# Sources of all sorted rows from one-hot matmuls instead of a table in device memory, and routed groups of 256 rows instead of 384

## The edit

It does two things, and both need the other's code.

1. The table `source_of_place` is gone, with its zeroing, the 20 scatters, the reading back in the loop and the waits for them. At the start of `routed`, 20 more one-hot matmuls give the sources of all tiles after the first four, from the same `hotp`. For that `hotp`, `tile_of` (the tile of each token) and `tokb` now outlive `attention` (`hotp` lies in `dense_raw`, from which zeros are stored to `y_sorted` early in `attention`, so DVE waits for those stores). In the loop POOL copies the group's two columns of `idx` to a small tile `now` and fetches by it. The place within the tile is now made by a shift and an and of the integer place.
2. `attention` and `routed` take groups of `RG` = 256 rows (`RT` = 2 tiles). The maximum number of groups rises from 13 to 16. `dense` keeps 384. With the routing above the number of groups executed is 1 + 5 + 5 = 11.

```diff
+    RG = 256
+    RT = RG // P
+    MAXG = N // RG + E - 1
+    TILES = MAXG * RT
...
-    src_dram = dram("source_of_place", ((MAXG + 1) * G, 1), I32)
...
-            for m in range(FT):
-                v_.tensor_scalar(above[:, m, :], posf[:], float((m + 1) * P), None, ALU.is_ge)
-                i = v_.tensor_scalar(below[:, m, :], posf[:], float((m + 1) * P), None, ALU.is_lt)
-            i.then_inc(s_ix, 1)
...
+            v_.tensor_scalar(tile_i[:, 0], posi[:], 7, None, ALU.logical_shift_right)
+            v_.tensor_scalar(tile_i[:, 1], posi[:], P - 1, None, ALU.bitwise_and).then_inc(s_ix, 1)
             dve.wait_ge(s_ix, 2)
+            v_.tensor_copy(tile_of[:], tile_i[:, 0])
+            v_.tensor_copy(posp[:], tile_i[:, 1]).then_inc(s_ix, 1)
...
 def routed(nc, c):
...
+        psi = ctx.enter_context(nc.psum_tensor("b_psi", [P, 512], F32))
...
             if isinstance(g, int) and g == 0:
-                return (0, 1, 2, 3), (), (), (4, 5, 6, 7)
-            return (0, 1, 2, 3), (4, 5), (6, 7), ()
+                return (0, 1, 2, 3), (), (4, 5, 6, 7)
+            return (0, 1, 2, 3), (4, 5, 6, 7), ()
...
             def gather(g):
 
+                after(pool, s_xt, GT * g)
+
                 if not isinstance(g, int):
-
-                    pool.wait_ge(s_xg, 16 * GT * g)
-                    pool.dma_start(idx[:, 0:GT], src_dram[bass.ds(g * G, G), :].rearrange("(m p) o -> p (m o)", p=P),
-                                   allow_slow_non_contiguous=True).then_inc(s_idx, 16)
-                    pool.wait_ge(s_idx, 16 * (g - 1))
-
-                after(pool, s_xt, GT * g)
-
+                    nc.gpsimd.tensor_copy(now[:], idx[:, bass.ds(g * GT, GT)]).then_inc(s_now, 1)
+                    pool.wait_ge(s_now, g - 1)
...
-            for t in range(NA):
-                rows = TAIL if t % NI == NI - 1 else P
-                nc.gpsimd.indirect_dma_start(
-                    out=src_dram, out_offset=bass.IndirectOffsetOnAxis(ap=posi[0:rows, t:t + 1], axis=0),
-                    in_=tok[0:rows, t:t + 1], in_offset=None).then_inc(s_scat, 16)
-            pool.wait_ge(s_scat, 16 * NA)
+            pool.wait_ge(s_idx, 3)
             store(0)
...
             n = count(pe)
+            pe.wait_ge(s_part, 2)
+            for t in range(NA):
+                i = nc.tensor.matmul(psi[:, 0:LT * 2], hotp[:, t, :], parts[:, t, :, :].rearrange("p m a -> p (m a)"),
+                                     start=(t == 0), stop=(t == NA - 1))
+            i.then_inc(s_found, 1)
             for m in range(GT):
                 turn(0, m)
```

More of the change, by code:

```diff
@@ L58, in build @@
     SCALE = float(D) ** -0.5
-    assert D == 64 and DM == 512 and FC == 4 and N % G == 0 and H == 8 and NI == 5
+    assert D == 64 and DM == 512 and FC == 4 and N % G == 0 and N % RG == 0 and H == 8 and NI == 5
     stack = ExitStack()
@@ L177, in attention @@
         iota_p = sb("iota_p", [P, P])
-        above = sb("above", [P, FT, NA])
-        below = sb("below", [P, FT, NA])
-        blocks_of = sb("blocks_of", [P, NA])
+        tile_i = sb("tile_i", [P, 2, NA], I32)
+        in_tile = sb("in_tile", [P, NA, FT])
         posp = sb("posp", [P, NA])
         parts = sb("parts", [P, NA, FT, 2], BF16)
-        hotp = sc[:].rearrange("p i w -> p (i w)").bitcast(BF16)[:, 0:NA * P].rearrange("p (t w) -> p t w", w=P)
         tparts = sb("tparts", [P, 2, NA])
-        tokb = sb("tokb", [P, NA, 2], BF16)
         onesb = sb("onesb", [P, P], BF16)
@@ L345, in body @@
                             sp.wait_ge(s_const, 2)
[L346 removed]
                         else:
[L348 removed]
+                            zero_y(range(KG + m - 1, MAXG, PH - 1))
             batches(sp, body)
@@ L414, in _ @@
                    allow_small_or_imprecise_dtypes=True)
-            for j in range(6):
+            for j in range(KG):
                 g.memset(thr[:, j:j + 1], float(G * j))
-            g.iota(tok[:], pattern=[[S, B], [P, NI]], base=0, channel_multiplier=1)
             g.iota(iota_e[:], pattern=[[1, E]], base=0, channel_multiplier=0, allow_small_or_imprecise_dtypes=True)
-            g.iota(iota_g[:], pattern=[[1, MAXG]], base=0, channel_multiplier=0,
+            g.iota(iota_t[:], pattern=[[1, c["TILES"]]], base=0, channel_multiplier=0,
                    allow_small_or_imprecise_dtypes=True)
-            g.memset(zero_i[:], 0)
             g.memset(zero_f, 0.0).then_inc(s_const, 1)
@@ L979, in routed @@
     NCH = 4 * FC
+    FT = 2 * GT
+    LT = MAXG * GT - FT
     with ExitStack() as ctx:
@@ L998, in routed @@
         psx = ctx.enter_context(nc.psum_tensor("b_psx", [P, 512], F32))
+        psi = ctx.enter_context(nc.psum_tensor("b_psi", [P, 512], F32))
+        early = y[:].rearrange("p m d -> p (m d)").bitcast(BF16)
+        in_tile = early[:, 0:NA * LT].rearrange("p (t m) -> p t m", m=LT)
+        parts = sb("parts", [P, NA, LT, 2], BF16)
+        idxf = sb("idxf", [P, LT])
+        now = sb("now", [P, GT], I32)
         s_wh = sem("weights_hi")
@@ L1242, in by_token, with mark_places, sources @@
                             v_.tensor_copy(dst[0:half, at + 1:at + NI], src[half:P, of:of + NI - 1])
+            def mark_places():
+                v_.tensor_tensor(in_tile[:], tile_of[:].unsqueeze(2).to_broadcast([P, NA, LT]),
+                                 iota_t[:, FT:].unsqueeze(1).to_broadcast([P, NA, LT]), ALU.is_equal).then_inc(s_part, 1)
+                dve.wait_ge(s_part, 1)
+                v_.tensor_tensor(parts[:], in_tile[:].unsqueeze(3).to_broadcast([P, NA, LT, 2]),
+                                 tokb[:].unsqueeze(2).to_broadcast([P, NA, LT, 2]), ALU.mult).then_inc(s_part, 1)
+            def sources():
+                found = psi[:, 0:LT * 2].rearrange("p (m a) -> p m a", a=2)
+                dve.wait_ge(s_found, 1)
+                v_.tensor_scalar(idxf[:], found[:, :, 1], float(c["D"]), None, ALU.mult).then_inc(s_idx, 1)
+                dve.wait_ge(s_idx, 1)
+                v_.tensor_tensor(idxf[:], idxf[:], found[:, :, 0], ALU.add).then_inc(s_idx, 1)
+                dve.wait_ge(s_idx, 2)
+                v_.tensor_copy(idx[:, FT:], idxf[:]).then_inc(s_idx, 1)
             n = count(dve)
+            mark_places()
             ahead(0, None, True)
+            sources()
             first(0)
```

73 lines of the change are left out of this document (39 added, 34 removed).

## What the kernel has to compute

```python
# attention (B, H, S, D = 4, 8, 576, 64), gives x of shape (N, DM) = (2304, 512)
# routed layer: E = 8, F = 1024
logits = x @ w_gate + modality_bias[modality_id]
e_idx = argmax(logits, axis=1)
probs = softmax(logits)
gate_w = probs[arange(N), e_idx]
for e in range(E):
    mask = e_idx == e
    if not mask.any(): continue
    h = maximum(x[mask] @ w1[e], 0)
    out[mask] = gate_w[mask, None] * (h @ w2[e])
# dense layer: out = sum over e of P[:, e] * (maximum(x @ w1b[e], 0) @ w2b[e])
```

## Baseline

| | |
|---|---|
| time, median of 3 runs | 2255.38 us (2252.9 to 2258.55) |
| the profiled execution's own time | 2267.42 us |
| its span | 2265.9 us |
| PE matmuls busy | 2148.8 us (95% of the span) |
| VectorE / ScalarE / GpSimd busy | 64% / 39% / 33% |
| mean DMA rate | 81 GB/s |

### Its profile

One profiled execution on the slowest core, in us unless ns is written; L12 is line 12 of the kernel. 1 busy time (PEld: TensorE's weight loads), 2 busy tenths in 40 slices (PEclk: granted clock), 3 DMA queues, 4 the chain that ended last, 5 costly groups with the idle time before them and its releaser, 6 DMA issues.

```text
span 2265.9 us, 35469 instructions
## 1 busy us (share of the span) xinstructions
PE 2148.8 (95%) x11845; PEld 1956.8 (86%) x11845; DVE 1440.7 (64%) x2761; ACT 877.1 (39%) x1972; POOL 752.5 (33%) x642
## 2 busy tenths in 40 slices
PE   7999996799995999999999999999999999999999
PEld 6888885689994889988999889999888988999988
DVE  7787764355544676666666666666666666666665
ACT  5666652244333333333333333333334333333332
POOL 3454431311103413332333233333233332333331
PEclk9999997899995999999999999999999999999999
DMA  4422203755523212221222221222122321222220
GB/s 107 125 72 67 58 23 99 149 169 169 164 76 103 84 38 75 75 73 58 66 66 75 91 68 57 75 75 75 62 70 61 98 72 59 64 67 75 75 70 33
DMA packets 154461, 183.29 MB, mean 81 GB/s; under 512 B 77248, under 2 KB 77248, under 8 KB 154304
## 3 DMA queue, kind: packets, MB, share of 16 engines
q1 hardware_dynamic: 148192, 163.98, 25.1%
q0 software_dynamic: 6112, 17.33, 2.4%
HBM read 159.99 MB, written 21.26 MB: 80 GB/s over the span
## 4 chain that ended last, share of the span: by engine, by line
PE 66%; DVE 1%; issue 0%; ACT 0%; ACTq 0%; DVEq 0%
PE c_pso L1547 11%; PE c_pso L1548 11%; PE c_pso L1549 11%; PE c_psp L1495 10%; PE c_psp L1498 10%; PE c_psp L1497 10%; PE c_psl L1473 0%; PE c_pst L1465 0%; DVE c_bl L1694 0%; DVE c_al L1671 0%; DVE c_hl L1758 0%; ACT c_bh L1586 0%; DVE c_prob L1748 0%; DVE c_prob L1736 0%; DVE c_acc L1822 0%
## 5 line engine op out<-in xcount | busy, mean ns | idle before, releaser
L1434 POOL TENSOR_TENSOR c_w2l<-c_w2r,c_w2h 128x512 fp32r<-128x512 f32 x192 | 242.8, 1299 | 977.7 <-ACT c_w2h L1592 977.7
L1495 PE MATMUL c_psp<-c_bh,c_ah 128*128 128x384 f32 x1344 | 455.4, 339 | 6.4 <-DVE c_u3c L1783 6.4
L1547 PE MATMUL c_pso<-c_w2h,c_hh 128*128 128x512 f32 x1152 | 450.6, 391 | 10.0 <-DVE c_acc L1822 9.1
L1498 PE MATMUL c_psp<-c_bh,c_al 128*128 128x384 f32 x1344 | 453.0, 337 | 0.0
L1497 PE MATMUL c_psp<-c_bl,c_ah 128*128 128x384 f32 x1344 | 452.7, 337 | 0.0
L1548 PE MATMUL c_pso<-c_w2l,c_hh 128*128 128x512 f32 x1152 | 450.7, 391 | 0.0
L1549 PE MATMUL c_pso<-c_w2h,c_hl 128*128 128x512 f32 x1152 | 450.7, 391 | 0.0
L1822 DVE SCALAR_TENSOR_TENSOR c_acc<-c_pso,c_prob,c_acc 128x512 f32<-128x512 f32 x264 | 198.0, 750 | 286.9 <-PE c_pso L1549 282.6
L1627 ACT ACTIVATE c_p<-c_psp 128x384 f32<-128x384 f32 x96 | 46.5, 484 | 577.4 <-PE c_psp L1498 577.3
L1547 PEld LDWEIGHTS c_pso<-c_w2h,c_hh 128*128 128x128 f32 x1152 | 217.4, 189 | 55.8 <-DVE c_acc L1822 9.9
L1495 PEld LDWEIGHTS c_psp<-c_bh,c_ah 128*128 128x128 f32 x1344 | 255.1, 190 | 10.9 <-DVE c_u3c L1783 7.0
(11 more groups left out here) (240 smaller groups left out, 3688.2 us busy)
## 6 DMA issues: line engine op xcount, KB each, us to landing
dense_raw<-in_moe_w SPq DMA_DIRECT2D x192, 256.0 KB, 3.7
c_w2r<-in_moe_w SPq DMA_DIRECT2D x192, 256.0 KB, 2.8
weights_raw<-in_moe_w SPq DMA_DIRECT2D x128, 256.0 KB
y_sorted<-b_y POOLq DMA_DIRECT2D x24, 256.0 KB, 3.7
y_sorted<-dense_raw SPq DMA_DIRECT2D x7, 768.0 KB, 5.2
out<-c_acc SPq DMA_DIRECT2D x18, 256.0 KB, 2.0
weights_raw<-in_q SPq DMA_DIRECT2D x32, 128.0 KB, 2.4
weights_raw<-in_k SPq DMA_DIRECT2D x32, 128.0 KB, 2.5
```

Source lines behind the costliest of these rows:

```text
L1434: g.tensor_tensor(w2l[:, j, :], w2r[:, j, :], w2h[:, j, :].bitcast(F32), ALU.subtract).then_inc(s_wl, 1)
L1495: t_.matmul(bank, ah[:, i, d, col], bh[:, i, d, :], start=(first and d == 0), stop=False, skip_group_check=True)
L1498: m = t_.matmul(bank, al[:, i, d, col], bh[:, i, d, :], start=False, stop=(d == CH - 1), skip_group_check=True)
L1547: t_.matmul(o, hh[:, f, tok], w2h[:, f, :], start=(q == 0), stop=False)
```

## Measured

The kernel now needs 1.4% less time.

The changed kernel takes 2224.14 us (median of 4 runs, 2223.01 to 2225.48) against 2256.97 us (4 runs, 2252.9 to 2258.55): a ratio of 0.9857, with a 95% interval of 0.984 to 0.9875. That is 32.8 us less. The forecast was 2217 us with a range of 2205 to 2238.

The account below looks back on a forecast made before the run. PE was taken as the bound, stalled mainly in the first `hidden`. Terms 20.7 + 0.9 + 2.8 + 17.6 - 2.0 - 1.5 = 38.5 us, off 2267.4, less 12.0 for the median: 2217 us, range 2205 to 2238.

Parts of the forecast that it names:

- The first group's stall: First group's `hidden`: 20.7 us lost because scatters' tiny packets fill the DMA engines; all of it expected to be gained.
- the 0.9 of the first turn: First turn of group 1: 0.9 us lost before the change, the 21.6 us lost in all less the 20.7.
- a constant 12.0 us: Whole kernel: the median taken as 12.0 us below the profiled execution, turning 2228.9 into 2217 us.
- "issue" and what waits: First `hidden`: PE's waits released by "issue" taken to mean its instruction stream comes late behind the tiny packets.
- two for each token: Stretch of the first `hidden`: 4464 packets under 512 B, about two for each of 2304 tokens.
- First group's weights: First `hidden`: chunks 4 to 15, issued after the first rows, land late; 2.0 us lost.
- The marking and the 20 matmuls: Start of `routed`: VectorE marking and 2.4 us of PE matmuls fit while PE awaits rows; cost nothing.
- An earlier start: Ahead of the first `hidden`: fewer dependent steps, one fetch and one tile's transposes fewer; 2.8 us gained.
- Smaller groups: `routed` loop: 256-column matmuls at 0.120 us, period 23.39 us, eleven groups in 256.3 us; 17.6 us gained.
- The rival with load and columns one after the other: `hidden`: 256-column matmul can't hide its weight load, costs 0.217 us; time 2319 us; chance 0.02.
- The first turn: First turn of group 1: waits for VectorE behind 16 small copies of `by_token`; 1.5 us lost.
- What must fit under PE: Loop: VectorE at 74%, ScalarE 14 us, fetch with 3.6 us spare, DMA at 224 GB/s; none the bound.

## Review

### Why the prediction was right, and where a term was off

The forecast was 2217, the time 2224.1. The mechanisms came as said, but for what PE waits for in the stall, which stays open; one term was too large, and the low clock in the first `hidden` was not foreseen.

*The first group's stall, 20.7 us: the mechanism right, the size wrong.* The scatters were the cause: without them the kernel with 384 rows is 13.1 us faster, 9.3 to 11.4 of it in the stage, and added at 256 they cost 19.7. But 20.7 came from one execution. With the 0.9 of the first turn the forecast gave the stage 21.6 lost microseconds, and the next two executions had 10.3 and 12.4: the term is 9 to 11 us too large. Subtracting a constant 12.0 us to come from the profiled execution to the median was the same mistake seen from the other end: the surplus over the median lay in this very term, so that the median has no 20.7 us to give back. The stage's terms, 35.7 us, met the 36.3 of the trace in front, and not the 25.0 and 27.1 against the other two looks at before. That the forecast is off by 7 us and not by 11 is due to small terms on the other side, above all the start; this part is luck.

*"issue" and what waits.* That the small transfers take up the DMA engines is shown: fewer bytes at the same share. That PE's instruction stream comes late behind them was read off one execution; no later kernel with scatters had those pauses. There the late thing is a weight chunk (16.8 to 19.4 us from issue to landing), and PE waits in the turn and in `hidden`, for what VectorE makes. The instruction stream as the late one stays argued, not shown.

*Packets of under 512 B as "two for each token": wrong.* The 4464 are those of 368 to 720 us and not of the stretch of the first `hidden`, which has 1020. And the changed kernel has no scatters and has them too:

```profile
DMA packets 33147, 66.76 MB, mean 190 GB/s; under 512 B 4592, under 2 KB 4592, under 8 KB 33136
```

Its count is above that of the earlier trace rows. In the same 352 us, one-hot with 384 has 3799 and the change with scatters 5150, so the scatters may be some 560 (5150 - 4592) to 665 (4464 - 3799) of them; the rest is something else. The count said nothing about the stall; the GB/s at a full share did.

*First group's weights, -2.0 us: 0.3 in the trace.* The rest lay under the slow matmuls, as the kernel with PE kept busy shows (1.9 us appear as soon as the clock is up). At 353 GB/s instead of 334 the chunks came a little faster besides.

*The marking and the 20 matmuls, nothing: right,* 1.12 us of PE inside a wait, and with groups of 384 the clock behind them is full.

*An earlier start, 2.8 us: too small.* The first hidden matmul starts at 387.1, 389.8 and 385.3 us in the three looks at before and at 383.0 in the changed kernel: 2.3 to 6.8 us, 4.4 in the mean. Most of it comes with the smaller group: the two kernels with the table and 256 rows start at 382.3 and 383.1, the one with one-hot sources and 384 at 386.3.

*Smaller groups, 17.6 us: right.* Distance 0.120 as forecast, period 23.35 against 23.39, eleven groups, 22 stores, and 15.7 us in the traces between 384 and 256 with one-hot sources. What was missing is the clock: behind 8 transposes instead of 12, 24 hidden matmuls ran at 1.2 GHz, 2.2 us. The rival with load and columns one after the other, 0.217 us, is refuted by the 0.120. The Trainium skill's rule for it ("TensorE: Matmul & The Clock Gate", section "The mechanism": a load overlaps only in another row group) is not borne out by these rows, in which load and matmul both use the whole array. The same section of the Trainium skill says in its opening that a load into the background weight buffer is pulled ahead as well; that would fit, but no run here shows which buffer a load goes to. The kernel with groups of 128 shows the other side, a distance of 0.11 us that no longer follows the columns.

*The first turn, -1.5 us:* 0.4.

*What must fit under PE: right.* No wait in the loop at 201 GB/s, VectorE 149.4 of 221 us, 68% where 74% was forecast. The spare of 3.6 us for the fetch was enough. The same budget tried from its other side has the right sign and is too mild: with the reading back kept, the forecast's numbers make it 2.9 - 5.1 + 1.3 = -0.9, a shortage, and waits of 2.6 us on the average were measured.

### What to carry to other kernels

A stage's loss read from one profiled execution is a sample: before it is put in a sum, set that execution's time against the timed median, and if it stands off, look in which stage before subtracting anything. A change to the size of a group is worth something only when the latency chain beside it (read back, fetch, turn) is shorter than the new period; here smaller groups were worth +26 us with the table and -19 us without it. And when a stall is removed, ask what it covered: the low clock had covered late weights, so curing one gave nothing.

### What the runs showed of the hardware

- Twenty scatters of 4-byte elements, 2304 in all, left the DMA share at 1.0 and cut what was moved from 353 to 221 GB/s in the first `hidden` and from 366 to 129 in the `output` behind it; a chunk of weights took 16.8 us from issue to landing instead of 5.3. Going without them and their table was worth 13 us with groups of 384; unread scatters added to groups of 256 cost 20.
- A table read back of 256 indices took 5.3 us in POOL's queue from its start to that of the fetch; the copy from SBUF that took its place took 0.2 us, with 0.84 us to the fetch.
- Of nine waits of PE between 1.7 and 4.5 us, six were followed by some 3 us at a granted clock of 0.50 and three (1.7, 2.2 and 3.1 us) by the full clock. With groups of 128, waits of about 1 us stood ahead of seven groups of 27 us at a mean of 0.62, and five others ahead of groups at the full clock.
- The first `hidden` had the full clock in each kernel with 12 transposes ahead of it (2.82 us), and 1.2 GHz for about 5 us in each with 8 (1.97 us), whether or not the 20 small matmuls ran before; with 28 more matmuls ahead of the 8 it had the full clock.
- A fp32r matmul with its weight load follows the last by 0.227 us at 512 columns, 0.173 at 384, 0.120 at 256 and 0.11 at 128, at the full clock.
